# Attention steps on VectorE: the sums of the last step between the row maxima, and 64 keys stored once more

## The edit

`guard_sum` and `invert_sum` take one tile each; `guard_sums` and `invert_sums` take the two tiles of a step in one instruction each, and are issued in the next step, one behind the first row maximum and one behind the second. The second threshold goes behind the first mask. GpSimd waits for the inverse of a duo of tiles. The near keys are stored with the second head's first 64 keys once more at their end, by one small DMA more a pair; the ninth tile's second head then reads one stretch of 288 keys where it read 224 and 64, which takes three matmuls out of the tile. The hunk left out renames the semaphore `q_last_moved` to `last_moved`.

```diff
--- before.py
+++ after.py
@@ -107,7 +107,7 @@
 
 
 
-            halves_odd = sb(att, "halves_odd", [P, 4 * QW + 2 * S], F32R)
+            halves_odd = sb(att, "halves_odd", [P, 4 * QW + 2 * (S + REM)], F32R)
             k_far = sb(att, "k_far", [P, 2, 2, KW], F32R)
 
 
...
@@ -305,11 +305,13 @@
             return halves(p)[:, (2 + half) * QW:(3 + half) * QW]
 
         def k_near(p, half):
-            return halves(p)[:, 4 * QW + half * S:4 * QW + (half + 1) * S]
+
+            at = 4 * QW + half * (S + REM)
+            return halves(p)[:, at:at + S + REM]
 
         def both_near(p, which):
 
-            flat = halves(p)[:, 0:2 * QW] if which else halves(p)[:, 4 * QW:4 * QW + 2 * S]
+            flat = halves(p)[:, 0:2 * QW] if which else halves(p)[:, 4 * QW:4 * QW + 2 * (S + REM)]
             return flat.rearrange("p (n c) -> p n c", n=2).bitcast(F32)
 
         def both_far(p):
@@ -394,10 +396,12 @@
                     sp.dma_start(both_far(p)[other(head), :, part],
                                  both_near(p, 1)[native(head), :, part]).then_inc(moved, 16)
 
-            def last_queries(p, moved):
+            def last_places(p, moved):
                 for to, rows in ((both_far(p), other(1)), (both_near(p, 1), native(1))):
                     sp.dma_start(to[rows, :, LAST_ONCE_MORE],
                                  both_near(p, 1)[native(1), :, LAST]).then_inc(moved, 16)
+                sp.dma_start(both_near(p, 0)[native(1), :, S:S + REM],
+                             both_near(p, 0)[native(1), :, 0:REM]).then_inc(moved, 16)
 
             def move_first():
 
@@ -414,7 +418,7 @@
                 for piece in range(2):
                     sp.wait_ge(split_done, NSPLIT * (p - 1) + Q_LO_PART - 1 + piece)
                     far_queries(p, PIECES[piece], q_moved[piece][p % 2])
-                last_queries(p, q_last_moved[p % 2])
+                last_places(p, last_moved[p % 2])
 
             def load_chunk(m):
 
@@ -440,7 +444,7 @@
             load_qk(1)
             move_first()
             load_qk(2)
-            last_queries(0, first_last_moved)
+            last_places(0, first_last_moved)
             move_k(1)
             move_q(1)
             load_v(0)
@@ -478,7 +482,7 @@
         def _(pool):
             def normalise(b, t):
                 n = TPB * b + t
-                wait_apart(pool, inv_done, n + 1, pool_passed)
+                wait_apart(pool, inv_done, n // 2 + 1, pool_passed)
                 inv = row_inv[:, t % 4:t % 4 + 1]
                 if t % TPP == 8:
 
@@ -801,17 +805,18 @@
                     thresh[:, at], expd[:, t % 2, :].rearrange("p (b c) -> p b c", b=2),
                     ALU.is_ge, ALU.mult, accum_out=row_sum[:, at]).then_inc(mask_done, 1)
 
-            def guard_sum(b, t):
-                n, at = TPB * b + t, slice(t % 4, t % 4 + 1)
-                dve.wait_ge(mask_done, n + 1)
+
+            def guard_sums(b, t0):
+                duo, at = (TPB * b + t0) // 2, slice(t0 % 4, t0 % 4 + 2)
+                dve.wait_ge(mask_done, 2 * duo + 2)
                 nc.vector.tensor_scalar(row_sum[:, at], row_sum[:, at], 1e-9, None,
                                         ALU.add).then_inc(guard_done, 1)
 
-            def invert_sum(b, t):
-                n, at = TPB * b + t, slice(t % 4, t % 4 + 1)
-                dve.wait_ge(guard_done, n + 1)
-                if positive(n - 3):
-                    dve.wait_ge(norm_done, n - 3)
+            def invert_sums(b, t0):
+                duo, at = (TPB * b + t0) // 2, slice(t0 % 4, t0 % 4 + 2)
+                dve.wait_ge(guard_done, duo + 1)
+                if positive(2 * duo - 2):
+                    dve.wait_ge(norm_done, 2 * duo - 2)
                 nc.vector.reciprocal(row_inv[:, at], row_sum[:, at]).then_inc(inv_done, 1)
 
             def g_chunk(layer, tau_, c, width):
@@ -841,17 +846,22 @@
 
             def step(b, j):
                 t0 = 2 * j - LEAD
-                if tile_lives(b, t0):
+
+
+                now, last = tile_lives(b, t0), tile_lives(b, t0 - 2)
+                if now:
                     row_max(b, t0)
+                if last:
+                    guard_sums(b, t0 - 2)
+                if now:
                     row_max(b, t0 + 1)
+                if last:
+                    invert_sums(b, t0 - 2)
+                if now:
                     threshold(b, t0)
+                    mask(b, t0)
                     threshold(b, t0 + 1)
-                    mask(b, t0)
                     mask(b, t0 + 1)
-                    guard_sum(b, t0)
-                    guard_sum(b, t0 + 1)
-                    invert_sum(b, t0)
-                    invert_sum(b, t0 + 1)
                 if known(b) and b == B and j in ACT_STEP:
 
                     dve.wait_ge(prep_turned, 4 * NPAIR)
@@ -957,14 +967,14 @@
                 if n == DIRECT_TILES:
                     pe.wait_ge(first_moved, 2 * MOVES)
                 elif n == 8:
-                    pe.wait_ge(first_last_moved, MOVES)
+                    pe.wait_ge(first_last_moved, 3 * 16)
                 elif i == 0 and p:
                     pe.wait_ge(k_moved, MOVES * p)
                     pe.wait_ge(q_moved[0][p % 2], moves_done(p))
                 elif i == 4 and p:
                     pe.wait_ge(q_moved[1][p % 2], moves_done(p))
                 elif i == 8 and p:
-                    pe.wait_ge(q_last_moved[p % 2], moves_done(p))
+                    pe.wait_ge(last_moved[p % 2], moves_done(p) // 2 * 3)
                 if positive(n - 1):
                     pe.wait_ge(mask_done, n - 1)
                 if n < 2:
@@ -981,26 +991,24 @@
 
                 low, high = (0, 0, HALF), (0, HALF, HALF)
                 if i < 8:
-                    todo = [(i % 2, i // 2 * P, ((low,), (high,)))]
+                    todo = [(i % 2, i // 2 * P, (low, high))]
                 else:
 
-                    todo = [(0, 4 * P, ((low,), (high,))),
-                            (1, S, (((0, REM, HALF),),
-                                    ((0, REM + HALF, HALF - REM), (HALF - REM, 0, REM))))]
+                    todo = [(0, 4 * P, (low, high)),
+                            (1, S, ((0, REM, HALF), (0, REM + HALF, HALF)))]
                 for head, at, keys in todo:
                     for term, (q_half, k_half) in enumerate(SCORE_TERMS):
                         for x in range(2):
                             rows, near = slice(D * x, D * x + D), x == head
                             q = (q_near if near else q_far)(par, q_half)[rows, at:at + P]
                             k = k_near(par, k_half) if near else k_far[:, par, k_half]
-                            for to, key, width in keys[x]:
-                                key -= 0 if near else FAR_KEYS[head].start
-                                last = nc.tensor.matmul(
-                                    ps_scores[:, 2 * (t % 2) + x, to:to + width], q,
-                                    k[rows, key:key + width],
-                                    start=term == 0 and (i < 8 or head == 0),
-                                    stop=(head, term, to + width) == (
-                                        todo[-1][0], len(SCORE_TERMS) - 1, HALF))
+                            to, key, width = keys[x]
+                            key -= 0 if near else FAR_KEYS[head].start
+                            last = nc.tensor.matmul(
+                                ps_scores[:, 2 * (t % 2) + x, to:to + width], q,
+                                k[rows, key:key + width],
+                                start=term == 0 and (i < 8 or head == 0),
+                                stop=term == len(SCORE_TERMS) - 1 and (i < 8 or head == 1))
                 last.then_inc(scores_ready, 1)
 
             def turn_main(b, t):
```

More of the change, by code:

```diff
@@ L146, in fused_attention_mlps @@
         q_moved = [[sem(f"q_moved{piece}{par}") for par in range(2)] for piece in range(2)]
-        q_last_moved = [sem("q_last_moved0"), sem("q_last_moved1")]
+        last_moved = [sem("last_moved0"), sem("last_moved1")]
         scores_ready = sem("scores_ready")
```

## The program it belongs to

```python
scores = scale * np.matmul(q, k.transpose(0, 1, 3, 2))
thresh = np.max(scores, axis=-1, keepdims=True) - tau
scores = np.where(scores >= thresh, scores, -1000000000.0)
scores = scores - np.max(scores, axis=-1, keepdims=True)
attn = np.exp(scores)
attn = attn / (np.sum(attn, axis=-1, keepdims=True) + 1e-09)
return np.matmul(attn, v).astype(np.float32)
...
h = x @ w_in
g = np.where(pos, h, np.where(neg, 0.0, (h + beta) ** 2 / (4.0 * beta)))   # first MLP
g = h - np.tanh(h)                                                        # second MLP
return (g @ w_out).astype(np.float32)
```

## Baseline

| | |
|---|---|
| median of the runs | 1080.09 us |
| profiled execution, its own time | 1080.86 us |
| its span | 1079.1 us |
| granted TensorE clock | 0.999 |
| busy, share of the span: TensorE | 98% |
| VectorE | 60% |
| ScalarE | 37% |
| GpSimd | 28% |
| chain that ended last: TensorE | 81% |
| chain that ended last: VectorE | 14% |

### One profiled run, no edit

The page is one execution under the profiler, slowest core; times in us unless marked ns, Lnnn a source line. Parts: engine busy times, 40 slices in busy tenths (PEclk is TensorE's granted clock), DMA queues, the critical chain, the costliest instruction groups (busy, mean ns, idle before and its releaser), DMA issues.

```text
span 1079.1 us, 18208 instructions
## 1 busy us (share of the span) xinstructions
PE 1058.9 (98%) x6848; PEld 876.0 (81%) x6848; DVE 649.2 (60%) x1484; ACT 401.6 (37%) x734; POOL 299.5 (28%) x349
## 2 busy tenths in 40 slices
PE   6999999999999999999999999999999999999998
PEld 5676667676799998888888888999898888888886
DVE  6999999999576555445445776634343334334332
ACT  4888888887452323223222322111111111111111
POOL 4767777778761000000000573700000000000000
PEclk9999999999999999999999999999999999999999
DMA  7746455543440000000000131201001001001001
GB/s 143 177 99 127 105 134 127 111 97 77 122 134 1 1 1 1 1 1 1 1 0 1 59 98 59 59 1 30 1 1 30 1 1 39 1 1 40 1 1 40
DMA packets 106727, 51.78 MB, mean 48 GB/s; under 512 B 64912, under 2 KB 102544, under 8 KB 106640
## 3 DMA queue, kind: packets, MB, share of 16 engines
q1 hardware_dynamic: 105456, 50.32, 19.0%
q10 hardware_dynamic: 1184, 0.30, 0.1%
HBM read 30.93 MB, written 4.72 MB: 33 GB/s over the span
## 4 chain that ended last, share of the span: by engine, by line
PE 81%; DVE 14%; issue 4%; ACT 0%; DMA 0%; SPq 0%; DVEq 0%; ACTq 0%
PE ps_h L1098 36%; PE ps_y L1124 36%; DVE neg_max L783 6%; DVE prob L799 5%; PE ps_scores L998 3%; PE ps_o L1077 3%; PE ps_pt L1017 1%; DVE thresh L789 1%; DVE row_sum L807 1%; DVE row_inv L815 1%; PE ps_rem L1023 1%; DMA qk_raw<-in_k_dram 0%; PE ps_rem L921 0%; PE ps_scores L930 0%; DVE x_halves L872 0%
## 5 line engine op out<-in xcount | busy, mean ns | idle before, releaser
L1098 PE MATMUL ps_h<-x_halves,w_late 128*128 128x512 f32 (+1 forms) x1440 | 316.0, 368 | 0.0
L1098 PEld LDWEIGHTS ps_h<-x_halves,w_late 128*128 128x128 f32 x1440 | 263.8, 188 | 36.1
L674 ACT ACTIVATE act_out<-ps_h 128x512 f32<-128x512 f32 (+1 forms) x80 | 44.5, 556 | 330.5 <-PE ps_h L1098 328.9
L1124 PE MATMUL ps_y<-g_hi,w_late 128*128 128x512 f32 (+1 forms) x480 | 146.4, 368 | 0.0
L1124 PE MATMUL ps_y<-w_late,g_hi 128*128 128x512 f32 x432 | 142.3, 390 | 0.0
L830 DVE TENSOR_TENSOR act_out<-ps_h,act_out 128x512 f32<-128x512 f32 (+1 forms) x80 | 51.0, 638 | 144.5 <-ACT act_out L674 144.5
L836 DVE CAST g_hi<-act_out 128x512 fp32r<-128x512 f32 (+1 forms) x160 | 79.7, 498 | 90.3 <-PE ps_y L1124 87.1
L839 DVE TENSOR_TENSOR g_lo<-act_out,g_hi 128x512 fp32r<-128x512 f32 (+1 forms) x160 | 123.4, 771 | 5.5
L667 ACT ACTIVATE act_out<-ps_h,neg_one 128x512 f32<-128x512 f32 (+1 forms) x80 | 51.7, 647 | 192.3 <-PE ps_h L1098 192.3
L490 POOL TENSOR_SCALAR prob<-prob,row_inv 128x576 f32<-128x576 f32 x144 | 105.7, 746 | 57.1 <-DVE row_inv L815 53.4
L624 ACT ACTIVATE expd<-ps_scores,neg_max 128x576 f32<-128x576 f32 x144 | 102.0, 741 | 35.9 <-DVE neg_max L783 35.7
(11 more groups left out here) (98 smaller groups left out, 1624.9 us busy)
## 6 DMA issues: line engine op xcount, KB each, us to landing
w_raw<-in_moe_w_in_dram SPq DMA_DIRECT2D x24, 256.0 KB, 2.9
w_raw<-in_moe_w_out_dram SPq DMA_DIRECT2D x24, 256.0 KB, 3.2
qk_raw<-in_k_dram SPq DMA_DIRECT2D x32, 144.0 KB, 3.3
out_dram<-xy SPq DMA_DIRECT2D x18, 256.0 KB, 3.0
qk_raw<-in_q_dram SPq DMA_DIRECT2D x30, 144.0 KB, 3.6
v_keys<-in_v_dram SPq DMA_DIRECT2D x32, 128.0 KB, 2.4
halves_odd<-halves_odd SPq DMA_DIRECT2D x24, 144.0 KB, 3.3
x_halves<-x_halves SPq DMA_DIRECT2D x21, 144.0 KB, 3.4
```

Source lines behind the costliest of these rows:

```text
L1098: last = nc.tensor.matmul(ps_h[:, c % 2, 0:width], w_in_block(w, c, kt), x_halves[:, x, kt, 0:width], start=kt == 0 and (w, x) == (0, 0), ...
L1124: last = nc.tensor.matmul(o, stays, moves, start=c == 0 and (w, g) == (0, 0), stop=c == NC - 1 and (w, g) == (1, 0))
```

## On the chip

The kernel now needs 2.0% more time.

The kernel became slower: 1102.49 us median (1102.04 to 1102.53) against 1080.09 us. The ratio is 1.0204, with a 95% interval of 1.0189 to 1.0218, so about 22 us in 72 steps, 0.31 us a step.

A forecast was written before the change was run, and what follows sets the result against it. VectorE, back to back at 3.50 us a step with TensorE close behind, was to bound attention; 7 us from steps plus 3 us from last tiles, less 7 us taken back, gave 3 us faster: 1077 us, range 1072 to 1085.

The forecast's parts named there:

- Guard and invert: Attention step on VectorE: 0.39 us leaves the step's end, two single instructions between row maxima take about 0.19 us.
- the price of a threshold behind a mask: Second mask waits for its threshold, released after 0.21 us; earlier that threshold was hidden and cost about 0.08 us of issue.
- A slip in the sum: Attention steps: about 0.10 us net left, so 3.40 us a step, and over 72 steps 7 us.
- what the sums leave behind: End of the attention step on VectorE: guard and invert, 0.39 us from 152.23 to 152.62 us, are taken out.
- the loop through TensorE: Second mask's end, scores, attend, turns, scores, row maximum, on to second mask's end: 7.2 us for two steps, 7.0 before.
- light steps: Attention steps expected to gain from the change; heavy steps, held by the TensorE loop, lose about as much.
- 7 of 10 us: Part of the summed gain taken back because heavy steps lose in the TensorE loop, leaving about 3 us faster.
- The last tile's scores: Last tile loses three small matmuls: 0.2 us of its 1.07 us, 16 times at most, 3 us.
- the small move: Third small move lengthens the queue, which seems to have slack; no time counted.
- the later inverse: GpSimd's normalising starts some 1.5 us later in each step, with seeming slack; no time counted.
- The danger named: Nearly every step in the TensorE loop, 3.60 us instead of 3.50, end about 1085 us; slower by over 0.2%: 0.32.

The follow-up runs named there:

- three-column guard: The changed kernel with its guard adding 1e-9 to three columns in place of two, the third being filler: 1101.31 us, ratio 1.0195 to the kernel before.

## Afterwards

### Why the prediction was wrong

The prediction was 3 us faster, 1077 us, with 1085 us as the upper bound. The kernel became 22 us slower.

**The main cause** is two side effects of the new order and the merged guard, about ten microseconds each. The second mask now waits for a threshold issued right before it (its start moved 0.305 us away from the first mask's), and the addition of 1e-9 to two columns (the guard) waits for GpSimd. Four kernels separate the two:

| guard | second threshold behind the first mask | both thresholds ahead |
|---|---|---|
| one instruction, two columns | 1102.49 us (the change) | 1093.99 us |
| two instructions, one column each | 1092.35 us | 1082.44 us |

With the thresholds put back alone 8.5 us return, with the guards split alone 10.1 us, with both 20.1 us. The kernel before took 1080.1 to 1080.9 us. In that kernel, moving the second threshold alone cost 17.5 us.

**Step that failed first: no wait was forecast for the merged guard.** Guard and invert were taken as half of what the two of each kind had cost, 0.19 us a step; they took 0.38 us (0.314 between the row maxima and 0.069 behind them). The merged guard, 128x2 fp32 in SBUF, waits for the GpSimd instruction under way: its median is 336 ns and its longest 1156 ns, against 153 ns for one column. 40 of its 45 long cases end with a 0.8 us GpSimd instruction that splits queries or keys. Split into one-column instructions at the same place, all 144 last 142 to 155 ns, 83 of them inside a GpSimd instruction. The old place, at the end of the step, was not tried with two columns; there 15 of 144 one-column guards ran inside a GpSimd instruction, so few would have had anything to wait for. Between 20 and 295 us 44 of 44 long guards end with GpSimd's instruction. The three-column guard waited like the two-column one (median 330 ns). Why this instruction waits with two and three columns and not with one, no run or counter here shows.

**Step that failed second: the price of a threshold behind a mask.** It was put at 0.21 us, less 0.08 us of issue won back ahead of the first mask. Both were read wrong from the chain of waits, in which a row merges two thresholds. By the single starts, a mask comes 0.28 to 0.30 us after the threshold that it needs, before the change too (0.121 us to the second threshold and 0.174 us on to the mask). So the first mask came no earlier without the second threshold ahead of it (0.961 us behind the second row maximum with that line alone moved, as before), and the second mask came 0.305 us later: the term was +0.13 us in the sum and +0.305 us on the chip. The second threshold had been free, since it ran in the time in which the first mask waited anyway.

**A slip in the sum.** The terms were 0.39 us less at the end of the step, 0.19 us more between the row maxima and 0.13 us more for the threshold. That leaves 0.07 us a step and a step of 3.43 us, 5 us over 72 steps, where the prediction wrote 0.10 us, 3.40 us and 7 us.

**Right in part: what the sums leave behind.** The end of the step became 0.380 us shorter (0.39 us forecast) in the changed kernel, where the later second mask leaves TensorE time for the next scores. With both side effects removed, the scores released by the first mask's end come 0.71 us after it at the earliest, 0.98 us on average, and in 69 of 69 steps the first row maximum starts as they are done. So the time from first mask to next first row maximum fell by 0.13 us only, the sums add 0.16 us further on, and the mean step is 3.66 us against 3.63 us before. VectorE's shortest step there is 3.40 us; that this is the forecast figure is luck, since that kernel has neither the moved threshold nor the merged guard that the forecast counted.

**Right in size, wrong in the conclusion: the loop through TensorE.** The prediction put this loop at 7.2 us for two steps against 7.0 us before, and still counted light steps as a gain. With both side effects removed the median of two steps is 7.20 us, against 7.01 us before, and every step is in the loop. What is left of the change came out 1.5 us slower (ratio 1.0013, 1.0003 to 1.0022), with waits for scores of 16.6 us against 5.8 us. The forecast took back 7 of 10 us; the chip took back all. The last tile's scores did get shorter as estimated, 1.05 us in the median in the changed kernel against 1.24 us before, from the first matmul's start to the last one's end. What this, the small move or the later inverse is worth alone was not tried.

**The danger named was real but not the one that cost 22 us.** The prediction named steps held by that loop, with 1085 us as the end. In the changed kernel idle time before the row maxima hardly changed (9.1 us against 9.0 us), and the first row maximum started as its scores were done in 29 of 69 steps, against 37 before. Late scores hold every step only once the thresholds are back ahead of the masks.

That is also why the thresholds put back alone returned 8.5 us and not 16 to 21 us. Of the 22 us of gap between the masks, about 10 us went into waiting for scores and about 5 us into longer guards, whose median rose to 516 ns because VectorE then reached them earlier in GpSimd's instruction (0.40 us of it left on average, against 0.31 us).

### What to carry to other kernels

Before two tiny instructions of VectorE are merged or moved, look at what GpSimd does at the new moment: here a 0.15 us instruction on two columns lasted up to 1.16 us beside GpSimd, and two instructions of one column each did not wait (142 to 155 ns). Keep a producer at least one independent instruction ahead of its consumer, and read the distance from single starts, not from merged rows: here the second threshold was free in the 0.295 us in which the first mask waited for its own threshold, and right ahead of the mask that needs it it cost 0.305 us. A shorter stretch on one engine brings time only as far as the next loop allows: here the end of a step gave 0.380 us in the changed kernel, and with scores on the path of every step 0.13 us. Sum the loop through the other engine before the gain is counted.

### What the runs showed of the hardware

- A VectorE `tensor_scalar` from SBUF to SBUF in fp32 with two or three columns waited for the end of the GpSimd instruction under way: 44 of 44 long ones with two columns and 47 of 47 with three end within 0.05 us of it, and none ran inside one. With one column all 144 passed in 142 to 155 ns, 83 of them inside a GpSimd instruction.
- A two-column reciprocal from SBUF to SBUF did not wait: 5 that ran inside a GpSimd instruction took 153 to 167 ns, 2 in the changed kernel 147 ns.
- GpSimd's instructions hardly lengthened: 106.2 us for the 144 normalisings against 105.7 us before, and 0.80 us for the median split that the guards wait for, as before.
- Start to start on VectorE, in the median: 0.121 us from the first threshold to the second before the change, 0.072 us from the reciprocal to the first threshold after it, 0.060 us between the two one-column guards with both side effects removed; and 0.28 to 0.30 us from a threshold to the mask that needs it, where the mask is the next instruction.
- In the changed kernel the granted TensorE clock was 0.87 on average in the first 20 us and 0.79 in the next 20 us of the profiled execution, and 1.00 in both before the change. It is no part of the loss: the one of five runs with a clock of 1.000 took 1102.04 us, the four at 0.992 to 0.994 took 1102.38 to 1102.53 us.
